# First product of the second feed-forward stage by Strassen's algorithm, with streamed weights

**Profile.** One profiled execution on the slowest core, in us unless ns is written; L12 is line 12 of the kernel. 1 busy time (PEld: TensorE's weight loads), 2 busy tenths in 40 slices (PEclk: granted clock), 3 DMA queues, 4 the chain that ended last, 5 costly groups with the idle time before them and its releaser, 6 DMA issues.

```text
span 499.7 us, 8063 instructions
## 1 busy us (share of the span) xinstructions
PE 489.7 (98%) x3042; PEld 406.0 (81%) x3042; DVE 237.4 (47%) x633; ACT 213.9 (43%) x441; POOL 136.7 (27%) x140
## 2 busy tenths in 40 slices
PE   8999899999999999999999999999999999999997
PEld 7666666787988988999888888888888888888885
DVE  3688678188525525533755454233333323323331
ACT  2788787177535534544643342142122223212212
POOL 3799999901110110223655442000000000000000
PEclk9999999999999999999999999999999999999999
DMA  9999994700000000710000000020000002000002
GB/s 222 201 219 216 214 268 132 310 0 1 1 0 1 0 2 1 280 57 0 1 0 1 1 0 1 0 85 0 1 0 1 0 0 84 0 0 0 0 0 84
DMA packets 41668, 29.80 MB, mean 60 GB/s; under 512 B 33452, under 2 KB 35500, under 8 KB 40620
## 3 DMA queue, kind: packets, MB, share of 16 engines
q1 hardware_dynamic: 41636, 29.37, 22.7%
HBM read 26.21 MB, written 3.15 MB: 59 GB/s over the span
## 4 chain that ended last, share of the span: by engine, by line
PE 84%; POOL 7%; DVE 5%; issue 2%; ACT 1%; POOLq 0%; DVEq 0%
PE bank L970 12%; PE bank L971 12%; PE bank L972 12%; PE bank L1198 9%; PE bank L1199 9%; PE bank L1200 9%; PE bank L1152 4%; PE bank L1154 4%; PE bank L1153 4%; POOL vblocks L435 4%; PE bank L1058 2%; PE bank L1029 2%; PE bank L1138 2%; POOL vw L494 2%; DVE hx L850 1%
## 5 line engine op out<-in xcount | busy, mean ns | idle before, releaser
L713 ACT ACTIVATE ex<-bank 128x512 f32<-128x512 f32 x48 | 28.7, 598 | 127.9 <-PE bank L972 127.9
L948 DVE TENSOR_SCALAR ex<-ex 128x512 f32<-128x512 f32 x48 | 21.6, 450 | 116.5 <-ACT ex L713 116.5
L972 PE MATMUL bank<-yt_lo,w2in_hi 128*128 (+1 forms) x192 | 74.7, 389 | 0.0
L971 PE MATMUL bank<-yt_hi,w2in_lo 128*128 (+1 forms) x192 | 74.7, 389 | 0.0
L1198 PE MATMUL bank<-w2out_hi,g_hi 128*128 128x512 f32 x192 | 74.7, 389 | 0.0
L1199 PE MATMUL bank<-w2out_lo,g_hi 128*128 128x512 f32 x192 | 74.7, 389 | 0.0
L1200 PE MATMUL bank<-w2out_hi,g_lo 128*128 128x512 f32 x192 | 74.7, 389 | 0.0
L970 PE MATMUL bank<-yt_hi,w2in_hi 128*128 (+1 forms) x192 | 74.7, 389 | 0.0
L953 DVE TENSOR_TENSOR g_lo<-gf,g_hi 128x512 fp32r<-128x512 f32 x48 | 46.5, 969 | 35.9 <-ACT g_hi L721 35.9
L721 ACT ACTIVATE g_hi<-gf 128x512 fp32r<-128x512 f32 x48 | 30.3, 632 | 49.0 <-DVE gf L950 49.0
L1152 PE MATMUL bank<-lnt_hi,wout_hi 128*128 128x384 f32 x128 | 45.6, 356 | 0.3 <-DVE lnt_lo L904 0.3
(11 more groups left out here) (110 smaller groups left out, 845.1 us busy)
## 6 DMA issues: line engine op xcount, KB each, us to landing
w2in_raw<-in_w_in SPq DMA_DIRECT2D x1, 4096.0 KB, 13.0
w2out_raw<-in_w_out SPq DMA_DIRECT2D x4, 1024.0 KB, 9.4
vblocks<-in_v SPq DMA_DIRECT2D x15, 256.0 KB, 5.5
kraw<-in_k SPq DMA_DIRECT2D x16, 192.0 KB, 6.6
qraw<-in_q SPq DMA_DIRECT2D x16, 192.0 KB, 4.5
out<-osb SPq DMA_DIRECT2D x12, 256.0 KB, 2.1
vw<-in_v SPq DMA_DIRECT2D x7, 384.0 KB, 6.8
win_raw<-in_w_in SPq DMA_DIRECT2D x4, 512.0 KB, 5.1
```

The lines of the kernel that those rows point to most:

```text
L971: pe.matmul(acc, al, bh, start=False, stop=False)
L972: last = pe.matmul(acc, ah, bl, start=False, stop=(i == n - 1))
```

**Timings so far.**

- median of 3 runs: 502.62 us (501.84 to 503.49)
- span of the profiled execution: 499.7 us
- PE busy: 489.7 us, 98%
- PEld busy: 406.0 us, 81%
- DVE busy: 237.4 us, 47%
- ACT busy: 213.9 us, 43%
- POOL busy: 136.7 us, 27%
- DMA: 29.80 MB, mean 60 GB/s
- granted TensorE clock: 9 tenths or more in all 40 slices

**Reference program.**

```python
x = attention(q, k, v)                       # 1536 x 512
h = x @ w_in                                 # 512 x 1024
solu = h * softmax(h)
y = layernorm(solu) * g_ln @ w_out           # 1536 x 512

h2 = y @ w2_in                               # 1536 x 512 by 512 x 2048
g = np.where(h2 > 0, h2, np.exp(np.minimum(h2, 0)) - 1)
out = g @ w2_out                             # 1536 x 2048 by 2048 x 512
```

**Patch.** The first product of the second stage is made in two passes of 768 tokens and, in a pass, in 8 units of 256 hidden columns. Tokens (2 x 384), inner features (2 x 256) and hidden columns (2 x 128) give a 2 by 2 by 2 block product, and seven products of blocks (Strassen's algorithm in Winograd's form) stand for the eight. The sums of token blocks and of weight blocks are made on POOL, and all blocks are then split; the products are added up in two PSUM banks and by copies (ACT) and additions (DVE) through SBUF. The weights of a unit are loaded, summed and split anew in both passes, in three slots. The second product runs in groups of three matmuls between the chain's steps, now into six banks. The first unit's chain steps stand between the last turns of the first stage. `ROWS_AND_TURNS` is as before. The diff, cut to its core (lines that it removes from functions shown above are left out):

```diff
+        A11, A12, A22, S1, S2, S3, S4, A21 = range(8)
+        B12, B11, B22, B21, T1, T3, T2, T4 = range(8)
+        KH = KD // 2
+        UNITS2 = KJ // 2 * B
+        WSLOTS, GSLOTS, OSLOTS, STEPS = 3, 3, 4, 7
...
-        psG = [bank(0), bank(1)]
-        psA = [bank(2), bank(3), bank(4), bank(5)]
+        psC = [bank(2), bank(3)]
+        psA = [bank(0), bank(1), bank(4), bank(5), bank(6), bank(7)]
...
+        FIRST_STEP = TURNS - STEPS + 1
+        PAIRS2 = 2 * UNITS2
+        PER_PASS = PAIRS2 // B
+        SLOT_GROUPS = (0, 2, 2, 2, 2, 2, 2)
+        Y_CHUNKS = ((0, 2), (2, 4), (4, 6), (6, 7))
+        Y_FIRST = 4
+        CHAIN = ((A11, B11, 0, True), (S1, T1, 1, True), (S2, T2, 0, False), (S4, B22, 1, False),
+                 (S3, T3, 0, False), (A12, B21, 1, True), (A22, T4, 0, False))
+        def chain_bank(u, k):
+            return psC[(CHAIN[k][2] + u) % 2]
+        def pair_used(n):
+            done = n // PER_PASS
+            return (out_in_psum, 2 * TG * (done + 1)) if n % PER_PASS == PER_PASS - 1 else (g_used, n + 1 - done)
+        def out_groups(u):
+            groups = []
+            for n in (2 * u - 3, 2 * u - 2):
+                if 0 <= n < PAIRS2:
+                    groups += [(n, t) for t in range(2 * TG)]
+            return groups
...
+            def load_w2in(u):
+                if u >= WSLOTS:
+                    sp.wait_ge(chain_step, STEPS * (u - WSLOTS + 1))
+                cols = slice(u % (KJ // 2) * 2 * P, (u % (KJ // 2) + 1) * 2 * P)
+                for h, first in enumerate((B12, B22)):
+                    sp.dma_start(wraw[u % WSLOTS][:, :, first:first + 2, :].rearrange("p k s c -> p k (s c)"),
+                                 w2_in[h * KH * P:(h + 1) * KH * P, cols].rearrange("(k p) c -> p k c", p=P)
+                                 ).then_inc(w2in_loaded[u % WSLOTS], 16)
+            def load_w2out(u):
+                if u >= WSLOTS:
+                    sp.wait_ge(*pair_used(2 * (u - WSLOTS) + 1))
+                rows = slice(u % (KJ // 2) * 2 * P, (u % (KJ // 2) + 1) * 2 * P)
+                sp.dma_start(vraw[u % WSLOTS][:, :, :], w2_out[rows, :].rearrange("(e p) n -> p e n", p=P)
+                             ).then_inc(w2out_loaded[u % WSLOTS], 16)
+            def store(i):
+                sp.wait_ge(out_copied, i + 1)
+                sp.dma_start(out[i * P:(i + 1) * P, :], osb[i % OSLOTS][:, :]).then_inc(stored[i % OSLOTS], 16)
+            sp.wait_ge(h_in_psum, 2 * TILES // B)
+            load_w2in(0)
             sp.wait_ge(h_in_psum, 2 * TILES)
...
+            load_w2in(1)
+            sp.wait_ge(lnt_in_psum, TURNS)
+            sp.wait_ge(sq_ready, TILES)
+            load_w2out(0)
+            sp.wait_ge(y_in_psum, KD * GROUPS)
+            load_w2in(2)
+            load_w2out(1)
+            load_w2out(2)
+            for u in range(1, UNITS2):
+                if u + 2 < UNITS2:
+                    load_w2in(u + 2)
+                if u == UNITS2 // B + 1:
+                    for i in range(2 * TG):
+                        store(i)
+                if 3 <= u + 1 < UNITS2:
+                    load_w2out(u + 1)
+            for i in range(2 * TG, TILES):
+                store(i)
+            for i in range(OSLOTS):
+                sp.wait_ge(stored[i], 16 * (TILES // OSLOTS))
...
+            wsteps, ysteps = [0], [0]
+            def w2in_sum(u, dst, x, y):
+                w = wraw[u % WSLOTS]
+                pool.tensor_tensor(w[:, :, dst, :], w[:, :, x, :], w[:, :, y, :], ALU.subtract).then_inc(w2in_sums, 1)
+                wsteps[0] += 1
+                pool.wait_ge(w2in_sums, wsteps[0])
+            def w2in_blocks(u):
+                pool.wait_ge(w2in_loaded[u % WSLOTS], 32 * (u // WSLOTS + 1))
+                w2in_sum(u, T1, B12, B11)
+                w2in_sum(u, T3, B22, B12)
+                w2in_sum(u, T2, B22, T1)
+                w2in_sum(u, T4, B21, T2)
+            def split_w2in(u):
+                pool.wait_ge(w2in_hi_ready, u + 1)
+                pool.tensor_tensor(wlo[u % WSLOTS][:, :, 1:8, :], wraw[u % WSLOTS][:, :, 1:8, :],
+                                   whi[u % WSLOTS][:, :, :, :].bitcast(F32), ALU.subtract).then_inc(w2in_split, 1)
+            def split_w2out(u):
+                pool.wait_ge(w2out_hi_ready, u + 1)
+                pool.tensor_tensor(vlo[u % WSLOTS][:, :, :], vraw[u % WSLOTS][:, :, :],
+                                   vhi[u % WSLOTS][:, :, :].bitcast(F32), ALU.subtract).then_inc(w2out_split, 1)
+            def y_sum(b, dst, x, y, op):
+                t = yraw[b]
+                pool.tensor_tensor(t[:, dst, :, :], t[:, x, :, :], t[:, y, :, :], op).then_inc(y_sums, 1)
+                ysteps[0] += 1
+                pool.wait_ge(y_sums, ysteps[0])
+            def y_blocks_a(b):
+                pool.wait_ge(y_copied, KD * HALVES * (b + 1))
+                y_sum(b, S1, A21, A22, ALU.add)
+                y_sum(b, S3, A11, A21, ALU.subtract)
+            def y_blocks_b(b):
+                y_sum(b, S2, S1, A11, ALU.subtract)
+                y_sum(b, S4, A12, S2, ALU.subtract)
+            def split_y(b, i0, i1, done):
+                pool.wait_ge(y_hi_ready, done)
+                pool.tensor_tensor(ylo[b][:, i0:i1, :, :], yraw[b][:, i0:i1, :, :],
+                                   yhi[b][:, i0:i1, :, :].bitcast(F32), ALU.subtract).then_inc(y_split, 1)
+            normalise_rows(0)
+            normalise_rows(1)
+            w2in_blocks(0)
+            normalise_rows(2)
+            y_blocks_a(0)
+            y_blocks_b(0)
+            split_y(0, 2, 7, 2)
+            normalise_rows(3)
             split_w2in(0)
+            w2in_blocks(1)
             split_w2in(1)
...
+            split_w2out(0)
+            for u in range(1, UNITS2):
+                if u + 1 < UNITS2:
+                    w2in_blocks(u + 1)
+                if u == 2:
+                    y_blocks_a(1)
+                if u == 3:
+                    y_blocks_b(1)
+                split_w2out(u)
+                if u + 1 < UNITS2:
+                    split_w2in(u + 1)
+                if 0 <= u - Y_FIRST < len(Y_CHUNKS):
+                    split_y(1, *Y_CHUNKS[u - Y_FIRST], u - Y_FIRST + 3)
...
...
+                    copy_y(c // KF - 1)
+            def copy_y(g):
                 for o in range(KD):
+                    block_of = (A11, A12) if g % HALVES == 0 else (A21, A22)
                     act.wait_ge(y_in_psum, KD * g + o + 1)
...
+                    act.activation(yraw[g // HALVES][:, block_of[o // KH], o % KH, :], psY[o][:, 0:GT],
+                                   ACT.Copy).then_inc(y_copied, 1)
+            def w2in_high(u):
+                act.wait_ge(w2in_sums, 4 * (u + 1))
+                if u == 0:
+                    act.wait_ge(h_in_psum, 2 * TILES)
+                act.activation(whi[u % WSLOTS][:, :, :, :], wraw[u % WSLOTS][:, :, 1:8, :], ACT.Copy).then_inc(w2in_hi_ready, 1)
+            def w2out_high(u):
+                act.wait_ge(w2out_loaded[u % WSLOTS], 16 * (u // WSLOTS + 1))
+                act.activation(vhi[u % WSLOTS][:, :, :], vraw[u % WSLOTS][:, :, :], ACT.Copy).then_inc(w2out_hi_ready, 1)
+            def y_high(b, i0, i1, sums):
+                act.wait_ge(y_copied, KD * HALVES * (b + 1))
+                act.wait_ge(y_sums, sums)
+                act.activation(yhi[b][:, i0:i1, :, :], yraw[b][:, i0:i1, :, :], ACT.Copy).then_inc(y_hi_ready, 1)
+            def copy_chain(u, k, dst):
+                act.wait_ge(chain_step, STEPS * u + k + 1)
+                act.activation(dst, chain_bank(u, k)[:, 0:GT], ACT.Copy).then_inc(chain_copied, 1)
+            def g_exp(n):
+                u, odd = n // 2, n % 2
+                act.wait_ge(chain_added, 3 * u + 2 + odd)
+                if odd:
+                    act.wait_ge(chain_copied, 4 * (u + 1))
+                if n >= 2:
+                    act.wait_ge(glo_ready, n - 1)
+                act.activation(ex[odd][:, :, :], hid[odd][:, :, :], ACT.Exp).then_inc(gexp_ready, 1)
+            def g_high(n):
+                act.wait_ge(elu_ready, n + 1)
+                if n >= GSLOTS:
+                    act.wait_ge(*pair_used(n - GSLOTS))
+                act.activation(g_hi[:, n % GSLOTS, :], ex[n % 2][:, :, :].rearrange("p h c -> p (h c)"),
+                               ACT.Copy).then_inc(ghi_ready, 1)
+            def copy_out(i):
+                act.wait_ge(out_in_psum, i + 1)
+                if i >= OSLOTS:
+                    act.wait_ge(stored[i % OSLOTS], 16 * (i // OSLOTS))
+                act.activation(osb[i % OSLOTS][:, :], psA[i % (2 * TG)], ACT.Copy).then_inc(out_copied, 1)
...
+                if m == TILES - 1:
+                    w2in_high(0)
...
+                    if c == FIRST_STEP:
+                        copy_chain(0, 0, u1[:, :])
+                    if c == FIRST_STEP + 1:
+                        copy_chain(0, 1, v5[:, :])
+                    if c == FIRST_STEP + 2:
```

(217 more changed lines are left out.)

129 lines of the change are left out of this document (20 added, 109 removed).

**Effect.** The edit cost 6.0% of the run time.

The kernel with the change takes 532.56 us (median of 4 runs, 531.84 to 533.62) against 502.66 us before: 1.0603 times the time, 95% interval 1.0582 to 1.0623. It is 30 us slower.

What follows compares the result with a forecast made beforehand. TensorE was taken to bound the second feed-forward stage, with the other engines' added work hidden in steady state. 502.6 less 14.5 saved plus 5 returned gave 493 us, range 489 to 500; faster 0.82, same 0.06, slower 0.12.

Steps and rivals of the forecast that it cites:

- TensorE bounds the stage: Second feed-forward stage: TensorE is busy for the whole 252.50 us, so the time between matmul issues counts.
- the saving is 14.5 us: First product of the second stage: 576 matmuls (130.8 us) become 672 shorter ones (116.3 us), 14.5 us less.
- the interval between matmul issues: TensorE's time per matmul in the second stage: 0.227 us for 512 moving columns, 0.173 for 384.
- POOL's 9.8 us: Each unit: POOL's block sums and both splits, 3,840 elements, take about 9.8 us and hide in steady state.
- ACT's 9.2: Each unit: ACT's 7,424 elements take 9.2 us and hide in steady state.
- DVE's 10.9: Each unit: DVE's 5,760 elements, at their slowest rate, take 10.9 us and hide in steady state.
- a unit of 15.4 us: TensorE's time for one unit: 42 matmuls at 0.173 us plus 36 at 0.227 us, 15.4 us.
- hold DVE at the start: Last layer-norm group: POOL's sums and split of the first tokens hold DVE, given 2 us.
- The strongest other way: TensorE stops 1.2 us in each of 16 units; 19 us return, giving 507 us; slower overall had chance 0.12.
- the 5 us of the start: Layer-norm hold 2 us, unit 1's chain 1, unit 2's late weights 2, pass boundary 0.5; returned as 5 us.

**Why the prediction was wrong.**

The forecast was 493 us, faster; the kernel took 532.6 us, slower by 30 us.

**The main cause.** While GpSimd (POOL) runs one of its sums or splits, the two instructions of the ELU and the subtractions of a split on VectorE (DVE), which read and write SBUF alone, do not run, and the other way round: 768 elements of the ELU took 0.56 to 4.35 us, and ended shortly after POOL's instruction did. (A reduction in SBUF was not held, 0.95 us in all cases, nor was an addition that reads PSUM.) The change gives POOL, in every one of 16 units, four sums of weight blocks and two splits, the longest of 4.1 us, and the second instruction of DVE's ELU now reads SBUF alone, where it read PSUM before. The ELU's first instruction on the first half of a unit's columns (768 elements) then takes 2.9 us on the mean, and 0.6 in a kernel with POOL nearly idle; ScalarE's copies stand behind it, and TensorE, which owns the path, waits for them. With POOL's weight work cut to a few elements and all else kept, the kernel took 500.3 us in place of 532.6. With both splits moved to DVE, so nothing left out, it took 502.7.

Point by point:

1. *TensorE bounds the stage and the saving is 14.5 us, by the interval between matmul issues.* The saving is right; TensorE bounds the stage only where the others do not hold it up. In the kernel with the splits on DVE, with one product added back to each unit, so eight for seven, the kernel took 13.9 us more and its waits fell by 3.3, against 16.7 us by the interval, to within the 1 to 2 us of half clock by which two executions differ. The interval has one small addition: six matmuls of 384 columns and then six of 512 take 2.43 us (442.43 to 444.86 in the trace of the kernel after), not the 2.40 of the two apart, some 3 us over the stage.

2. *In steady state POOL's 9.8 us, ACT's 9.2 and DVE's 10.9 hide behind a unit of 15.4 us.* This is the step that failed. Each engine's load was compared with the unit by itself, as if they ran side by side. The prediction did let POOL hold DVE at the start, for 2 us, but put the same hold at nothing in the 15 units behind it. POOL's work of a unit, by the least durations, is 4.0 + 4 x 0.72 + 2.4 = 9.3 us (10.9 with its own waits for DVE), about as forecast; the second pass's token sums and splits, 20 us with POOL otherwise idle, come on top in the first pass, 2.5 us a unit, and stood in no sum. DVE's six all-SBUF instructions take 2 x (0.56 + 0.95 + 0.96) = 4.9 us beside an idle POOL. What excludes each other must be added: by this estimate 9.3 + 2.5 + 4.9 = 16.7 us against 15.4 in the first pass. In the second it is 14.2, which fits, but a hold of 4 us can still make a link of the chain late: TensorE was idle for 8.6% of the time from 262 to 395 us and for 5.7% from 395 to 490. The warning was in the trace of the kernel before, behind a mean: `g_lo`, the low part of the ELU's result, shows 969 ns, which is 692 ns with POOL idle and 1,552 ns on the mean while POOL splits weights. The prediction took it for DVE's slowest rate. In the kernel before this cost nothing, since TensorE did not wait for it: it was busy for the whole 252.5 us.

   The Trainium skill says this in "SBUF — State Buffer", section "Who interferes with whom": a DVE instruction in a 2-port mode contends with GpSimd, one with two SBUF inputs with a GpSimd instruction that reads SBUF, and the other "fully blocks". By this the ELU and the splits exclude each other. This case's traces agree: the `tensor_scalar` and the two-input ELU instruction stretched to 4.35 and 4.29 us at most, and the additions with one operand in PSUM stayed at 0.54 to 0.56 us.

3. *The strongest other way: 1.2 us of waiting in each unit, by POOL's longer turn or a copy queued behind a weight split on ACT, 507 us.* Near in the waiting, by luck, and too small by half in the time. (Its 507 leaves out the 5 us of the start; with them the sum is 512.) TensorE was idle for 22.7 us in the stage, where 19 were named, but 14.7 of them were for a copy that stood behind ACT's wait for DVE, not behind a weight split, and 2.0 were for POOL. What had no term at all was the clock: after waits the granted clock fell to half (0.52 from 320 to 324 us, in and behind a wait of 3.56 us). TensorE was busy for 26.2 us at half clock, with issues of 384 columns 0.32 us apart in place of 0.173, so by estimate 12 us went that way.

4. *The start gives back 5 us.* Too small: with the splits on DVE, 8.3 us of waits, nearly all in unit 1 and before, and 4.5 us of work at half clock, which costs about 2, remain, and a new order of unit 1 took 4.0 us off (498.7 us, the one version that beats the kernel before).

The account: the span of the kernel before, 499.7, less 14.5, is 485.2 us; 22.7 us idle in the stage, 12 of clock, 3 from the alternation, 1.4 more idle between 200 and 235 us, and 2.3 because the second issue behind each of 20 waits came 0.08 to 0.17 us late (252.64 to 253.13) make 526.6. The profiled span is 531.8; 5 us have no name here.

What did not help is part of the cause too. POOL's splits in pieces of 256 elements brought the ELU instruction down to 0.8 us, but POOL now waited for DVE and paid more starts, seven pieces 6.9 us for one of 4.1, TensorE waited 23.5 us for POOL's splits, and the kernel took 544.6. Copies and additions put ahead of the blocked instructions only moved the wait to the next copy, 527.2 and 531.8 us. What went with a faster kernel was less time in which the two exclude each other: DVE takes 1.2 us for a part of 1,024 elements of w2_in (mean in the second pass of the 498.7 us kernel), and POOL took 2.4 for the 1,024 of w2_out.

Left open: how the gain of moving the splits divides between fewer holds by POOL and POOL's shorter total, since every run that changed one changed the other. Shown is that POOL's weight work, with the holds that come of it, costs the 32 us; the share of each is not.

**What to carry to other kernels.**

Before engines are given work "in their idle time", add the long elementwise instructions of VectorE that touch SBUF alone and those of GpSimd in one sum, as for one engine, and compare that with the period (here 16.7 us against 15.4); a mean duration that is above the least for its shape is a sign of it. Elementwise work that must run beside VectorE's was cheaper on VectorE itself, which had room (1.2 against 2.4 us for 1,024 elements), and cutting it up on GpSimd did not free it (544.6 us). A wait of TensorE can cost more than its length: price the half clock behind it, here 12 us behind 22.7 of waits.

**What the runs showed that was not expected.**

Work moved from POOL to DVE made the two together less busy: from 262 to 395 us they went from 189 to 155 us, although more of the stage was done in that time. POOL needs longer for an element, and durations include the blocking. No idle stretch of TensorE in the stage was longer than 3.6 us, and yet its clock was at half for 30.6 us in all. A POOL instruction has a fixed cost: seven of 256 elements take at least 7 x 0.716 = 5.0 us, one of 1,792 takes 4.02, so about 0.16 us for each of the six more.
